# Decay magnitudes: squares split between VectorE and GpSimd, pieces in single file on ScalarE, rough factor in PSUM

## What was changed

GpSimd squares and adds pieces 2 and 3, after VectorE has squared and added pieces 0 and 1; ScalarE squares nothing. The tiny constant that was added to the sum of squares goes into the bias of the root. ScalarE takes the pieces strictly one after another, with a load of each of the two tables for each piece. The exponential writes its rough factor into PSUM, into one of two areas of 1152 columns that alternate, and the Newton step and the factor's product read and write it there. For the areas, the six PSUM banks of `twin` and `pair` become one tensor.

```diff
--- before.py
+++ after.py
@@ -224,6 +224,7 @@
         causal = sb("causal", [C, C])
         tiny_bias, lift_bias = sb("tiny_bias", [P, 1]), sb("lift_bias", [P, 1])
         floor_bias = sb("floor_bias", [P, 1])
+        floor2_bias = sb("floor2_bias", [P, 1])
         early = sb("early", [P, 1])
         before = sb("before", [P, P], bf16)
         ones = sb("ones", [P, P], bf16)
@@ -278,16 +279,18 @@
         ssq, ms, rms, rr, fac = (region(51456 + n * NT, NT) for n in range(5))
 
         bank = [ctx.enter_context(nc.psum_tensor(f"bank{i}", [P, 512], fp32)) for i in range(2)]
-        twin = [ctx.enter_context(nc.psum_tensor(f"twin{i}", [P, 2, 512], fp32)) for i in range(2)]
-        pair = ctx.enter_context(nc.psum_tensor("pair", [P, 2, 512], fp32))
-        bank += [t[:, i, :] for t in twin + [pair] for i in range(2)]
+        wide_bank = ctx.enter_context(nc.psum_tensor("wide_bank", [P, 6, 512], fp32))
+        bank += [wide_bank[:, i, :] for i in range(6)]
+        twin = [wide_bank[:, 2 * i:2 * i + 2, :] for i in range(2)]
+        pair = wide_bank[:, 4:6, :]
+        factor = [wide_bank[:, 3 * i:3 * i + 3, :].rearrange("p k w -> p (k w)")[:, 0:PW] for i in range(2)]
 
         DV = 34
         x_at = [t.rearrange("p k w -> p (k w)")[:, 0:2 * NB * DV].rearrange("p (n r d) -> p n r d", n=NB, r=2)
-                for t in (twin[0][:], twin[1][:], pair[:])]
+                for t in (twin[0], twin[1], pair)]
         by_block = A.rearrange("p (n j) r d -> p n j r d", j=JB)
 
-        names = """consts_ready y_cleared v_loaded v_turned v_evac v_scored v_ready small_loaded squares_ready norm2_ready mag_ready log_done mag_inverse vec_chain
+        names = """consts_ready y_cleared v_loaded v_turned v_evac v_scored v_ready small_loaded norm2_ready norm2_summed mag_ready log_done mag_inverse vec_chain
             inv_summed inv_ready
             a_scaled prefix_prod prefix_done block_end x_put rest_done q_scaled q_scaled_last k_half k_scaled inv_squares q_turned q_evac k_turned k_evac k_evac_late
             ends_ready ends_stored min_ready min_turned safe_ready
@@ -483,6 +486,16 @@
                                     base=0, pattern=[[1, P]], channel_multiplier=-1))
             made(pool.iota(token_no[:], pattern=[[0, 1]], base=1, channel_multiplier=1,
                            allow_small_or_imprecise_dtypes=True))
+            pool.wait_ge(s["norm2_ready"], 3)
+            for n, p in enumerate(range(2, NPC)):
+                pool.wait_ge(a_loaded[p], 32)
+                for half in range(2):
+                    x = RAW[:, half, p * PS:(p + 1) * PS, :]
+                    pool.tensor_tensor(MAG[:, p, half].rearrange("p (i d) -> p i d", d=D), x, x, ALU.mult)\
+                        .then_inc(s["norm2_summed"], 1)
+                pool.wait_ge(s["norm2_summed"], 3 * n + 2)
+                pool.tensor_tensor(MAG[:, p, 0], MAG[:, p, 0], MAG[:, p, 1], ALU.add).then_inc(s["norm2_summed"], 1)
+
             pool.wait_ge(s["a_scaled"], NPC)
             rest = [region(27648 + i * 2 * NB * (D - DV), NB, 2, D - DV) for i in range(2)]
             for j in range(JB - 1):
@@ -609,8 +622,11 @@
 
 
             def magnitude(p):
-                act.wait_ge(s["norm2_ready"], p + 1)
-                act.activation(MAG[:, p, 1], MAG[:, p, 0], ACT.Sqrt).then_inc(s["mag_ready"], 1)
+                if p < 2:
+                    act.wait_ge(s["norm2_ready"], p + 2)
+                else:
+                    act.wait_ge(s["norm2_summed"], 3 * (p - 1))
+                act.activation(MAG[:, p, 1], MAG[:, p, 0], ACT.Sqrt, bias=floor2_bias[:, 0:1]).then_inc(s["mag_ready"], 1)
 
             def log(p):
                 act.wait_ge(s["mag_ready"], p + 1)
@@ -618,32 +634,19 @@
 
             def inverse(p):
                 act.wait_ge(s["log_done"], p + 1)
-                act.activation(MAG[:, p, 0], MAG[:, p, 0], ACT.Exp, scale=-1.0).then_inc(s["mag_inverse"], 1)
+                if p >= 2:
+                    act.wait_ge(s["a_scaled"], p - 1)
+                act.activation(factor[p % 2], MAG[:, p, 0], ACT.Exp, scale=-1.0).then_inc(s["mag_inverse"], 1)
 
             act.wait_ge(s["consts_ready"], 3)
             act.activation(early[:], tiny_bias[:, 0:1], ACT.Sqrt)
-            def squares(p):
-                act.wait_ge(a_loaded[p], 32)
-                for half in range(2):
-                    act.activation(steps(MAG[:, p, half]), raw(half, p), ACT.Square).then_inc(s["squares_ready"], 1)
-
-            def inverses(pieces):
+            for p in range(NPC):
+                if p >= 1:
+                    act.preload_act_table_set("sqrt_and_others")
+                magnitude(p)
                 act.preload_act_table_set("natural_log_exp_and_others")
-                for p in pieces:
-                    log(p)
-                    inverse(p)
-
-            squares(1)
-            magnitude(0)
-            inverses((0,))
-            act.preload_act_table_set("sqrt_and_others")
-            magnitude(1)
-            magnitude(2)
-            inverses((1, 2))
-            squares(3)
-            act.preload_act_table_set("sqrt_and_others")
-            magnitude(3)
-            inverses((3,))
+                log(p)
+                inverse(p)
 
 
             def put_x(j):
@@ -940,20 +943,14 @@
                                               reverse0=True))
 
 
-            def norm2(p):
+            def squares(p):
                 dve.wait_ge(a_loaded[p], 32)
-                if p % 2 == 1:
-                    dve.wait_ge(s["squares_ready"], p + 1)
-                else:
-                    for half in range(2):
-                        link(dve.tensor_tensor(steps(MAG[:, p, half]), part(RAW[:, half], p),
-                                               part(RAW[:, half], p), ALU.mult))
-                dve.scalar_tensor_tensor(out=MAG[:, p, 0], in0=MAG[:, p, 0], scalar=TINY,
-                                         in1=MAG[:, p, 1], op0=ALU.add, op1=ALU.add)\
-                   .then_inc(s["norm2_ready"], 1)
+                for half in range(2):
+                    link(dve.tensor_tensor(steps(MAG[:, p, half]), part(RAW[:, half], p),
+                                           part(RAW[:, half], p), ALU.mult))
 
             def scale_a(p):
-                u, m, t = MAG[:, p, 0], MAG[:, p, 1], MAG[:, p, 2]
+                u, m, t = factor[p % 2], MAG[:, p, 1], MAG[:, p, 2]
                 dve.wait_ge(s["mag_inverse"], p + 1)
                 refine(u, m, t, 1e-6)
                 link(dve.scalar_tensor_tensor(out=u, in0=m, scalar=0.999, in1=u, op0=ALU.min, op1=ALU.mult))
@@ -961,13 +958,12 @@
                                   both(steps(u)), ALU.mult).then_inc(s["a_scaled"], 1)
 
             link(dve.memset(floor_bias[:], FLOOR * 2.0 ** LIFT))
-            for p in range(NPC - 1):
-                norm2(p)
-            scale_a(0)
-            scale_a(1)
-            norm2(NPC - 1)
-            scale_a(2)
-            scale_a(3)
+            dve.memset(floor2_bias[:], TINY).then_inc(s["norm2_ready"], 1)
+            for p in range(2):
+                squares(p)
+                dve.tensor_tensor(MAG[:, p, 0], MAG[:, p, 0], MAG[:, p, 1], ALU.add).then_inc(s["norm2_ready"], 1)
+            for p in range(NPC):
+                scale_a(p)
             dve.wait_ge(s["a_scaled"], NPC)
```

## The computation

```python
mag = np.sqrt(a_re * a_re + a_im * a_im)
scale = np.minimum(mag, 0.999) / (mag + 1e-06)
a_re_n, a_im_n = (a_re * scale, a_im * scale)
for t in range(S):
    ar, ai = (a_re_n[:, :, t, :, None], a_im_n[:, :, t, :, None])
    new_re = ar * S_re - ai * S_im
    new_im = ar * S_im + ai * S_re
    kv = np.einsum('bhd,bhe->bhde', k[:, :, t], v[:, :, t])
    S_re, S_im = (new_re + kv, new_im)
    y[:, :, t] = np.einsum('bhd,bhde->bhe', q[:, :, t], S_re)
# then: top-1 mixture of 8 experts (relu MLP, capacity), and rms norm + silu-gated MLP
```

## Where the time went without the edit

| what | before |
|---|---|
| time, median of 3 runs | 596.03 us (595.77 to 596.98) |
| the profiled execution's own time | 598.54 us |
| its span | 596.8 us |
| busy, share of the span: PE / DVE / ACT / POOL | 86% / 63% / 44% / 17% |
| chain that ended last, by engine | PE 71%, DVE 22%, DMA 2%, issue 2%, ACT 2% |
| DVE, tenths busy in the first ten of 40 slices | 4 9 9 9 9 9 9 9 9 5 |
| POOL, the same | 2 0 0 8 5 8 4 0 0 0 |

### One profiled run, no edit

The page is one execution under the profiler, slowest core; times in us unless marked ns, Lnnn a source line. Parts: engine busy times, 40 slices in busy tenths (PEclk is TensorE's granted clock), DMA queues, the critical chain, the costliest instruction groups (busy, mean ns, idle before and its releaser), DMA issues.

```text
span 596.8 us, 9524 instructions
## 1 busy us (share of the span) xinstructions
PE 510.6 (86%) x3672; PEld 471.0 (79%) x3672; DVE 373.8 (63%) x689; ACT 262.7 (44%) x496; POOL 104.0 (17%) x110
## 2 busy tenths in 40 slices
PE   0019946468999959999999999999999999999998
PEld 0009935358999938999999998888998889988897
DVE  4999999995888676888888775544303243122320
ACT  4935354693323445665776665445202342022210
POOL 2008584001000022118710020500010000100000
PEclk9999986687999967999999999999999999999999
DMA  8991000237957157776998645300000000000001
GB/s 317 355 223 18 1 1 1 82 159 205 225 134 143 49 153 254 250 237 194 270 336 266 238 165 189 107 0 2 14 32 10 0 1 13 27 14 0 1 13 41
DMA packets 63290, 70.69 MB, mean 118 GB/s; under 512 B 34976, under 2 KB 52768, under 8 KB 62736
## 3 DMA queue, kind: packets, MB, share of 16 engines
q1 hardware_dynamic: 57392, 59.87, 34.5%
q0 software_dynamic: 2880, 7.30, 4.1%
q10 hardware_dynamic: 2976, 2.96, 1.5%
HBM read 55.89 MB, written 14.22 MB: 117 GB/s over the span
## 4 chain that ended last, share of the span: by engine, by line
PE 71%; DVE 22%; DMA 2%; issue 2%; ACT 2%; SPq 0%; ACTq 0%; DVEq 0%; POOLq 0%
PE twin L1713 29%; PE pair L1799 13%; PE twin L1755 10%; PE bank L1713 4%; DVE arena L939 2%; DVE arena L1036 2%; DVE arena L938 2%; DVE pair L1038 2%; PE twin L1599 2%; DVE arena L1020 2%; PE bank L1580 1%; DVE arena L960 1%; DMA arena<-in_a_im_dram 1%; PE twin L1554 1%; PE bank L1554 1%
## 5 line engine op out<-in xcount | busy, mean ns | idle before, releaser
L1459 DVE TENSOR_TENSOR HF<-arena,twin 128x512 f32<-128x512 f32 x36 | 24.8, 688 | 94.6 <-PE twin L1713 94.6
L1713 PE MATMUL twin<-XNT,WG 128*128 128x512 f32 x324 | 79.5, 390 | 0.3 <-DVE XNT L1363 0.3
L1713 PE MATMUL twin<-XNT,WV 128*128 128x512 f32 x324 | 79.3, 389 | 0.0
L1799 PE MATMUL pair<-WO,HT 128*128 128x384 f32 x432 | 76.0, 335 | 0.0
L1799 PEld LDWEIGHTS pair<-WO,HT 128*128 128x128 f32 x432 | 75.0, 188 | 0.2
L898 ACT ACTIVATE arena<-twin 128x512 f32<-128x512 f32 x36 | 21.5, 598 | 121.5 <-PE twin L1713 121.4
L1713 PEld LDWEIGHTS twin<-XNT,WG 128*128 128x128 f32 x324 | 60.7, 188 | 13.1 <-DVE XNT L1363 0.6
L1713 PEld LDWEIGHTS twin<-XNT,WV 128*128 128x128 f32 x324 | 60.8, 188 | 12.7
L1755 PE MATMUL twin<-W,HT 128*128 128x384 f32 (+1 forms) x384 | 69.2, 338 | 0.0
L1755 PEld LDWEIGHTS twin<-W,HT 128*128 128x128 f32 (+1 forms) x384 | 66.3, 181 | 0.2
L1505 PE MATMUL bank<-ident,arena 96*104 96x96 f32 x64 | 13.8, 372 | 44.3 <-DMA arena<-in_moe_w_gate_dram 42.5
(11 more groups left out here) (223 smaller groups left out, 973.0 us busy)
## 6 DMA issues: line engine op xcount, KB each, us to landing
S<-in_moe_w_dram SPq DMA_DIRECT2D x32, 768.0 KB, 5.5
kh_scratch<-arena SPq DMA_DIRECT2D x4, 1152.0 KB, 4.2
arena<-kh_scratch SPq DMA_DIRECT2D x6, 576.0 KB, 5.6
arena<-decay_scratch SPq DMA_DIRECT2D x14, 192.0 KB, 5.4
arena<-in_a_re_dram SPq DMA_DIRECT2D x4, 576.0 KB, 7.3
arena<-in_a_im_dram SPq DMA_DIRECT2D x4, 576.0 KB, 8.7
arena<-in_q_dram SPq DMA_DIRECT2D x4, 576.0 KB, 13.7
arena<-in_k_dram SPq DMA_DIRECT2D x4, 576.0 KB, 16.8
```

Of the source, the lines that this page charges most:

```text
L1459: dve.tensor_tensor(HF[:, f % 2, :], SG[:, f % 2, :], bank[4 + f % 2][:, 0:TB], ALU.mult)\
L1713: last = pe.matmul(to, l, r, start=(n == 0), stop=(n == len(steps) - 1))
L1799: last = pe.matmul(bank[6 + n % 2][:, 0:DM], h2(f, a)[:, t * P:(t + 1) * P], WO[:, b, f, :], start=(f == 0 and k == 0), stop=(f == FT2 - 1 ...
```

## Timing with the edit

The kernel now needs 0.5% less time.

| what | changed kernel |
|---|---|
| time, median of 6 runs | 593.9 us (592.41 to 595.91) |
| the kernel before, 6 runs beside them | 597.16 us (595.77 to 597.61) |
| ratio, 95% interval | 0.995 (0.9929 to 0.9971) |
| the profiled execution's own time | 593.52 us |
| its span | 591.7 us |

A forecast was written before the change was run, and what follows sets the result against it. VectorE's decay scaling was taken to bound the stage: first factor at 15.5 plus 4 x 6.65 gives 42.1, 42.4 with the late fourth root. Against 45.72 that gains 3.3 us less some tenths: 592.9 us, range 591.0 to 595.0.

The forecast's parts named there:

- some tenths: Taken off the 3.3 us gain because ScalarE's copies for the prefix products must fit between its evacuations of v.
- the prediction's list of what was removed and added: Decay stage: VectorE loses third-piece squares (2.75) and two sums (1.36 each), ScalarE four squares; two table loads of 1.28 added.
- the stage's end goes through to the kernel's end: Scaling the last decays, ending at 45.72 us, gates everything downstream; what this stage loses is lost from the end too.
- GpSimd and VectorE would not shut each other out: Decay stage: GpSimd keeps 2.64 us per 1152 columns beside VectorE; shutting out was the strongest way to slower (slower 0.05).
- The prediction's price for this case, 608 us: If both engines shut each other out: 5.0 ns a column, GpSimd's six passes end near 49 instead of 30.7, kernel about 608 us.
- VectorE and not ScalarE sets the pace: Scaling the decays: VectorE needs 6.65 us a piece against ScalarE's about 6.15, so 15.5 + 4 x 6.65 = 42.1.
- GpSimd's squares, taken at 2.64 us each: GpSimd's passes over pieces 2 and 3, at 2.64 us for 1152 columns, starting about 14.7, pieces ready at 22.7 and 30.7.
- a slip of 1.6 us: ScalarE's fourth root wants its sum at 29.1 and slips by 1.6; factor at 35.6 to 35.9, scaling ends at 42.4.
- ScalarE's round of a piece: ScalarE's two table loads, root, log and exponential for each piece, about 6.15 us; first factor out at 15.5.

## Review

### Why the prediction was right

It forecast a gain of 3.3 us less some tenths, 592.9 us (591.0 to 595.0); the runs gave 593.9 us beside 597.16, a gain of 3.3 us between the medians and of 3.0 us by the ratio of 0.995 (0.9929 to 0.9971). The forecast was taken off 596.03 us, the median of the first three runs of the kernel before.

**The main cause** is that GpSimd took work off VectorE, which sets the pace from the landing of the first decays to the scan. Between its first sum of squares and the start of the prefix products VectorE needed 35.2 us before (10.55 to 45.75) and 31.8 us after (10.99 to 42.75). Of these 3.4 us, 2.7 are work: VectorE lost the squares of one piece and two sums (5.5 us) and took over the squares of piece 1 from ScalarE (2.75), which the prediction's list of what was removed and added leaves out; its sum does not use them. The other 0.8 us is waiting: 1.84 us for ScalarE's squares before, 1.00 us for the first factor after. With the squares and sums of all four pieces on VectorE, and ScalarE as changed, the kernel took 600.95 us, 1.0069 times the one before (1.0038 to 1.0099). So what GpSimd does is worth some 7 us, more than the whole gain; the rest of it pays for what VectorE took over from ScalarE.

**That the stage's end goes through to the kernel's end** was read from the chain of waits, and held: with two passes of 1.36 us added on VectorE in this stage, the kernel was back at 0.9996 times the one before (0.9976 to 1.0016). The times fix the loss of 2.7 us only to some 1.7 us; the traces fix it further for the stretch that follows, which took 89.37 us in the changed kernel and 89.50 with the two passes.

**That GpSimd and VectorE would not shut each other out** was the step with the most at stake; the prediction rested it on a pass of GpSimd that took 2.64 us while VectorE worked with an operand in PSUM. In the changed kernel VectorE's passes of 1152 columns took 1.35 to 1.36 us and GpSimd's sums 2.63. With the factor back in SBUF, these passes of VectorE took up to 3.65 us, and the kernel 604.83 us, 1.0142 times the one before (1.0109 to 1.0176). So the placement in PSUM decides the sign of the change. By the Trainium skill, "SBUF — State Buffer", section "Who interferes with whom" and the list under "SBUF: two separate sides", the two engines contend only for a port pair that they share, which a VectorE pass with two SBUF inputs needs against a GpSimd pass that reads SBUF. The traces agree: 1.36 us with one input in PSUM, up to 3.65 with both in SBUF. The Trainium skill also calls this an exclusive lock for the whole instruction, and there too the trace agrees: with the factor in SBUF the two engines took strict turns, four of VectorE's passes ending 1.21 or 1.22 us after a pass of GpSimd had ended, and six of them lost 11.1 us beside GpSimd's passes, which need 13.6 us alone. The prediction's price for this case, 608 us, does not come out of its own rows: with the last sum at 49 us, 4.85 us for root, load, log and exponential and 6.65 for the scaling, the stage would end near 60.5, 14.8 us late, and the kernel would take about 611 us.

**That VectorE and not ScalarE sets the pace** was right, narrowly: in the changed kernel VectorE waited 1.00 us for the first factor, and each later one came 0.4 to 1.1 us before VectorE wanted it. With ScalarE's pieces 1 and 2 grouped, as before the change, VectorE waited 4.28 us and the kernel took 598.46 us, 1.0035 times the one before (1.0018 to 1.0052): the two additional table loads buy the independence of piece 1 from GpSimd's late sum.

**What was mis-sized:**
- GpSimd's squares, taken at 2.64 us each, took 2.09 (4.17 for two); only its sums took 2.63. Its pieces came at 22.0 and 28.8 us, not 22.7 and 30.7, and the fourth root, for which a slip of 1.6 us was forecast, started at 29.93, the moment ScalarE was free for it.
- ScalarE's round of a piece, taken at 6.15 us, took 6.30, since the root with its bias takes 1.25 us and not 1.16. It stayed below VectorE's 6.65.
- The "some tenths" for ScalarE's copies beside the prefix products were nothing: from the start of these products to TensorE's last transposes of k it is 89.37 us in both kernels.
- The first decays landed 0.4 us later in the execution profiled after (6.84 against 6.40 us; 6.26 to 6.42 in the four other executions of changed code), which hides that much of the stage's gain: 3.0 us instead of 3.4.

**What is not shown to be the change:** the profiled spans differ by 5.1 us. Of the 2.1 us beyond the stage, 1.5 lie behind the gather of the expert's rows, where three transposes took 0.90 us in one execution and 0.55 in the other, with granted clocks of 0.50 and 0.73 over the stretch; 0.6 lie in the scan, with granted clocks of 0.80 and 0.89 over its first 14.9 us. Kernels with the changed code behind the stage took 375.3 to 377.0 us from the gather on and 83.4 to 85.4 us for the scan, where the kernel before took 377.3 and 84.4. The kernel before ranged over 3.5 us in 22 runs and the changed one over 3.5 us in 6. The 22 runs fall into two groups with none between: nine of 595.17 to 595.81 us, with granted clocks of 0.965 to 0.968 over the whole run, and thirteen of 597.12 to 598.67, with 0.957 to 0.963 in eleven of them and 0.966 and 0.968 in two. So the kernel before has faster executions too, and the group that a median falls in moves it by about 2 us. The lowest and the highest of the 22 both lie 2.8 us above the lowest and the highest of the changed kernel. The Trainium skill, "TensorE: Matmul & The Clock Gate", section "What's actually happening", has the number of matmuls at the lower clock vary from run to run of the same kernel, and the time of one as well. The traces agree as far as they go: the same code behind the stage was seen at either level. What decides in an execution whether the clock rises there was not tried.

### What to carry to other kernels

Before work is moved to GpSimd beside a busy VectorE, look whether VectorE's passes in that time take both operands from SBUF. Here a free PSUM area for the intermediate that VectorE reads again and again turned a loss of 1.4% into a gain of 0.5%. When an input comes later than before, look at which work is batched with it: a grouping that saved two table loads of 1.28 us cost 4.3 us once one member of the group was late. And take a saving from the medians or from the stage itself, not from the difference of two profiled spans: here it was 5.1 us in the spans, and 3.0 in the stage and by the ratio.

### What the runs showed of the hardware that I had not expected

A GpSimd multiply whose two inputs are the same 1152 columns took 2.09 us, an add of two different stretches 2.63 us: 1.8 against 2.3 ns a column. Whether the shared source or the operation makes the difference was not tried. A ScalarE pass of 1152 columns took 1.25 us for the root with the bias from memory, against 1.16 us for the root without one, so moving the tiny constant from VectorE's sum into the root costs 0.1 us a piece, off the path here.
